# Four weight maxima: from small TensorE products to small transfers through DRAM

**Trace summary.** The page is one execution under the profiler, slowest core; times in us unless marked ns, Lnnn a source line. Parts: engine busy times, 40 slices in busy tenths (PEclk is TensorE's granted clock), DMA queues, the critical chain, the costliest instruction groups (busy, mean ns, idle before and its releaser), DMA issues.

```text
span 563.5 us, 12006 instructions
## 1 busy us (share of the span) xinstructions
PE 555.2 (99%) x4484; PEld 435.6 (77%) x4484; DVE 435.2 (77%) x742; ACT 297.2 (53%) x570; POOL 234.1 (42%) x214
## 2 busy tenths in 40 slices
PE   9999999999999999999999999999999999999997
PEld 5899988666666666666566668888888888888886
DVE  2446789799785878878776889899887889785656
ACT  1345667555864526554346555756555466545442
POOL 2657982277520034423586633346223252231002
PEclk9999999999999999999999999999999999999999
DMA  7999893000055448996385561324931627435302
GB/s 243 340 371 369 316 346 86 2 20 1 19 80 182 173 128 227 238 262 198 113 252 148 99 208 53 126 71 114 216 131 67 206 85 204 111 126 169 114 1 76
DMA packets 83962, 88.65 MB, mean 157 GB/s; under 512 B 39994, under 2 KB 66370, under 8 KB 83268
## 3 DMA queue, kind: packets, MB, share of 16 engines
q1 hardware_dynamic: 81556, 83.14, 49.7%
q10 hardware_dynamic: 1872, 3.21, 1.6%
q0 software_dynamic: 480, 1.57, 0.9%
HBM read 65.09 MB, written 13.64 MB: 140 GB/s over the span
## 4 chain that ended last, share of the span: by engine, by line
PE 84%; DVE 11%; issue 2%; DMA 2%; ACT 1%; SPq 0%; POOL 0%; DVEq 0%; ACTq 0%; POOLq 0%
PE bank L818 34%; PE bank L921 19%; PE bank L839 16%; PE bank L617 3%; PE bank L587 2%; PE bank L628 2%; PE bank L694 2%; DMA arena<-w 2%; DVE arena L1731 1%; PE bank L638 1%; DVE arena L1662 1%; PE bank L600 1%; DVE arena L1477 1%; PE bank L762 1%; PE bank L945 1%
## 5 line engine op out<-in xcount | busy, mean ns | idle before, releaser
L818 PE MATMUL bank<-arena 128*128 128x256 f16 x2016 | 255.6, 273 | 1.5 <-DVE arena L1785 0.5
L818 PEld LDWEIGHTS bank<-arena 128*128 128x128 f16 x2016 | 196.1, 98 | 52.3 <-DVE arena L1785 1.5
L839 PE MATMUL bank<-arena 128*128 128x512 f16 x576 | 143.9, 379 | 0.1
L921 PE MATMUL bank<-arena 128*128 128x256 f16 x966 | 120.3, 273 | 0.0
L921 PEld LDWEIGHTS bank<-arena 128*128 128x128 f16 x966 | 94.5, 98 | 10.9
L839 PEld LDWEIGHTS bank<-arena 128*128 128x128 f16 x576 | 56.1, 98 | 43.3 <-issue 0.4
L2258 POOL TENSOR_TENSOR arena<-arena 128x256 f32<-128x256 f32 x23 | 20.9, 909 | 135.0 <-DVE arena L1889 129.7
L1863 DVE TENSOR_TENSOR arena<-arena 128x512 f16<-128x512 f32 (+1 forms) x70 | 55.2, 841 | 18.6 <-ACT arena L1290 18.6
L1210 ACT ACTIVATE arena<-arena 128x512 f16<-128x512 f32 x48 | 30.2, 629 | 46.4 <-DVE arena L1785 43.7
L1290 ACT ACTIVATE arena<-arena 128x512 f16<-128x512 f32 (+1 forms) x94 | 50.2, 572 | 1.8 <-DVE arena L1878 1.6
L1731 DVE SCALAR_TENSOR_TENSOR arena<-arena 128x512 f16<-128x512 f32 x48 | 36.0, 750 | 14.4 <-ACT arena L1210 14.4
(11 more groups left out here) (149 smaller groups left out, 818.3 us busy)
## 6 DMA issues: line engine op xcount, KB each, us to landing
arena<-fold_dram SPq DMA_DIRECT2D x24, 896.0 KB, 4.7
arena<-w SPq DMA_DIRECT2D x48, 256.0 KB, 5.7
arena<-w SPq DMA_DIRECT2D x24, 512.0 KB, 6.0
arena<-attn SPq DMA_DIRECT2D x15, 512.0 KB, 6.1
fold_dram<-arena SPq DMA_DIRECT2D x8, 896.0 KB, 4.9
arena<-attn SPq DMA_DIRECT2D x4, 1024.0 KB, 9.6
out<-arena SPq DMA_DIRECT2D x12, 256.0 KB, 5.8
x_near<-arena ACTq DMA_DIRECT2D x6, 256.0 KB, 6.1
```

Source lines behind the costliest of these rows:

```text
L818: last = nc.tensor.matmul(bank_, wst[:, i, wx, w, kt, :], xs[s % 2][:, x, ux, :, kt, :], start=not started and k == 0, stop=k == 5, skip_g ...
L839: last = nc.tensor.matmul(ops[t][:], hT[n % 2][:, half, hx, t * P:(t + 1) * P], wdn[:, i, wx, half * DM:(half + 1) * DM], start=first and ...
L921: last = nc.tensor.matmul(acc[q][:, HT * t:HT * t + HT], block_[:, P * t:P * t + P], wd2[:, m % 4, wx, SHARE_W[q], :], start=i == 0 and t ...
```

**Timings so far.**

- median of 3 runs: 564.3 us
- the profiled execution: 565.33 us, span 563.5 us, granted TensorE clock 0.999
- busy, share of span: TensorE: 555.2 us, 99%
- VectorE: 435.2 us, 77%
- ScalarE: 297.2 us, 53%
- GpSimd: 234.1 us, 42%
- small products, L788 (8 matmuls) and L793 (8 matmuls): 1.5 us and 1.5 us busy
- transfers of 256 KB from the weights, issue to landing: 5.7 us
- transfers of 512 KB from the weights, issue to landing: 6.0 us

**Computes.**

```python
def _moe_ref(x, w_ch1, w_ch2):
    X = np.fft.fft(np.fft.fft(x, axis=1), axis=2)
    u = x + np.real(X).astype(np.float32)
    mu = np.mean(u, axis=-1, keepdims=True)
    var = np.mean((u - mu) ** 2, axis=-1, keepdims=True)
    un = (u - mu) / np.sqrt(var + 1e-06)
    return (u + np.maximum(un @ w_ch1, 0.0) @ w_ch2).astype(np.float32)

def _moe2_ref(x, g_ln, w_ch1, w_ch2):
    mu = np.mean(x, axis=-1, keepdims=True)
    var = np.mean((x - mu) ** 2, axis=-1, keepdims=True)
    xn = (x - mu) / np.sqrt(var + 1e-06) * g_ln
    return (x + np.maximum(xn @ w_ch1, 0.0) @ w_ch2).astype(np.float32)

def reference(**kwargs):          # arguments sorted by prefix: moe_, moe2_, the rest
    attn_out = _attn_ref(**attn_kwargs)          # (2, 8, 768, 64)
    x = np.ascontiguousarray(attn_out.transpose(0, 2, 1, 3)).reshape(B, S, H * D)
    x = _moe_ref(x=x, **moe_kwargs)
    return _moe2_ref(x=x, **moe2_kwargs)
```

**Patch.** For the second weight, for the fourth with the gain, and for the third, the column or columns of `wmax` are written to a small DRAM tensor (128 or 256 values of 4 bytes) and read back so that every partition receives all values; one VectorE reduction (`all_maxima`) then gives `wall`. The second's two transfers are on the sync queue, the others' on ScalarE's, which waits in its program for what each transfer needs. The read-back of the second lands in `ones`, which nothing else uses by then. The third's `largest_of_all` stands earlier (pair 17, after the second VectorE sum), its `power_of_two` too; `power_of_two(4)` and `out_scale(1)` stand later. The first weight is handled as before.

```diff
--- before.py
+++ after.py
@@ -223,6 +223,7 @@
         raw4 = [part(177 * KB, SLOT), part(g2_at, SLOT)]
         sum4, spread4 = ring[0], part16(96 * KB, 2, 7, HT)
         raw3, sum3 = [raw4[0], ring[1], raw4[1]], [ring[0], ring[2], ring[3]]
+        spread_tops = part(181 * KB, 2 * P)
         loose, raw_max = part16(177 * KB, SLOT), ring[1]
         sum1 = [part((24 + 4 * c) * KB, SLOT) for c in range(6)] + raw4
         corner, corner16 = part(138 * KB, HT), part16(139 * KB, 2, HT)
@@ -238,6 +239,7 @@
         powrow_bank, kcol_bank = bank[4], bank[5]
 
         pow_dram = nc.dram_tensor("pow_dram", [H, PITCH], F32).ap()
+        tops_dram = nc.dram_tensor("tops_dram", [3, 2 * P], F32).ap()
         fold_dram = nc.dram_tensor("fold_dram", [SLOTS, P, 2 * 7 * HT], F16).ap()
         x_near, x_far = ([nc.dram_tensor(f"x_{name}{b}", [S // 2, DM], F32).ap() for b in range(B)]
                          for name in ("near", "far"))
@@ -256,6 +258,7 @@
         w_chunk_in = [[sem(f"w{m}_in{c}") for c in range(SLOTS)] for m in range(2)]
         fold_in, wmax_in = w_chunk_in[0][0:4], w_chunk_in[0][4:8]
         w3_in, w4_in, w3max_in = w_chunk_in[1][0:3], w_chunk_in[1][3:5], w_chunk_in[1][5]
+        tops_out, tops_in = w_chunk_in[1][6:8]
         zeroed, st_mul, ex_done = sem("zeroed"), sem("st_mul"), sem("ex_done")
         qd_done, kd_done = sem("qd_done"), sem("kd_done")
         qk_done, mask_done, kv_done, pv_done = sem("qk_done"), sem("mask_done"), sem("kv_done"), sem("pv_done")
@@ -312,6 +315,23 @@
             eng.dma_start(to.rearrange("p (h n) -> p h n", h=2), w2_view[m][c]).then_inc(done, 16)
 
 
+        def send_maxima(eng, k):
+
+            lo, n = ((1, 1), (3, 2), (2, 1))[k]
+            eng.wait_ge(wmax_done, (2, 4, 5)[k])
+            eng.dma_start(tops_dram[k, 0:n * P].rearrange("(p m) -> p m", m=n), wmax[:, lo:lo + n]).then_inc(tops_out, 16)
+
+        def fetch_maxima(eng, k):
+
+            n = (1, 2, 1)[k]
+            eng.wait_ge(tops_out, 32 + 16 * k)
+            if k == 0:
+                eng.wait_ge(wb_done, 1)
+            if k == 2:
+                eng.wait_ge(wall_done, 4)
+            eng.dma_start((ones, spread_tops, spread_tops)[k][:, 0:n * P],
+                          bass.AP(tops_dram.tensor, 2 * P * k, [[0, P], [1, n * P]])).then_inc(tops_in, 16)
+
         def mirrored(v, n):
 
             return bass.AP(v.tensor, v.offset + DM - 1, [v.ap[0], [DM, 2], [-1, n]])
@@ -333,12 +353,6 @@
 
         def tiles2(v):
             return v.rearrange("p (t n) -> p t n", t=2)
-
-        def turns(hi):
-            return {3: 4, 5: 3}.get(hi, hi)
-
-        def scales(hi):
-            return {3: 5, 5: 4}.get(hi, hi)
 
         def flips(s, n):
 
@@ -449,6 +463,8 @@
                              pieces[n % 4].rearrange("p x t f -> p (x t f)"),
                              transpose=True).then_inc(flip_done[n % 4], 16)
 
+            send_maxima(sp, 0)
+            fetch_maxima(sp, 0)
             sp.wait_ge(fix_done, B)
             sp.dma_start(grow, bass.AP(g_row.tensor, 0, [[0, P], [1, DM]])).then_inc(grow_in, 16)
             for n in range(7):
@@ -754,8 +770,6 @@
                     pe.wait_ge(de_done, j - 1)
                 if j == 1:
                     pe.wait_ge(zeroth_out, 1)
-                if j == 3:
-                    pe.wait_ge(top_done, 2)
                 banks = bank[4 + 2 * (j % 2):6 + 2 * (j % 2)]
                 for sin in (1, 0):
                     for dc in range(2):
@@ -784,12 +798,12 @@
 
             def spread_rows(lo, hi, to=spare):
 
-                pe.wait_ge(wmax_done, scales(hi))
+                pe.wait_ge(wmax_done, hi)
                 nc.tensor.matmul(to[0:hi - lo, 384:512], wmax[:, lo:hi], ident, start=True, stop=True).then_inc(row_done, 1)
 
             def spread_back(lo, hi, to=spare):
 
-                pe.wait_ge(top_done, scales(hi))
+                pe.wait_ge(top_done, hi)
                 nc.tensor.matmul(to[:, 300:300 + hi - lo], ones[0:hi - lo, :], wtop[0:hi - lo, 0:hi - lo],
                                  start=True, stop=True).then_inc(wb_done, 1)
 
@@ -856,7 +870,6 @@
                     late_features(LATE[n], 1)
                 if n == 0:
                     pe.wait_ge(ev_done, NT)
-                    spread_back(1, 2)
                 pe.wait_ge(z11_out, n)
                 pe.wait_ge(z12_out, n)
                 product(n, chain[1 - n % 2], A12, B21, False, p2_done)
@@ -874,25 +887,16 @@
                     down(n - 1, 1, 1)
                 pe.wait_ge(p7_out, n + 1)
                 product(n, seventh[:, 0:HT], A22, T4, True, p4_done)
-                if n == TOPS4:
-                    spread_rows(3, 5)
-                if n == TOPS3:
-                    spread_rows(2, 3)
                 if before:
                     down(n - 1, 1, 2)
                 pe.wait_ge(u2_out, n + 1)
                 product(n, a, S1, T1, True, p5_done)
                 if n == 0:
-                    pe.wait_ge(wall_done, 2)
                     middle_row(1)
                 if before:
                     down(n - 1, 1, 3)
                     down(n - 1, 0, 0)
                     down(n - 1, 0, 1)
-                if n == TOPS4:
-                    spread_back(3, 5)
-                if n == TOPS3:
-                    spread_back(2, 3)
                 pe.wait_ge(z22_out, n + 1)
                 product(n, a, S4, B22, True, p3_done)
                 if before:
@@ -996,8 +1000,6 @@
             pe.wait_ge(fix_done, 1)
             for k in range(KT):
                 turn(k)
-                if k == 2:
-                    spread_rows(1, 2, bank[6])
             features(3)
 
             for n in range(SEVEN):
@@ -1138,11 +1140,6 @@
 
                 act.wait_ge(sp_done, B)
                 nc.scalar.activation(mid[0:1, :], spare[0:1, 0:FQ], ACT.Copy).then_inc(mid_out, 1)
-
-            def second_wall():
-
-                act.wait_ge(wb_done, 2)
-                nc.scalar.activation(wall[:, 1:2], spare[:, 300:301], ACT.Copy).then_inc(wall_done, 1)
 
             def deviation(s):
 
@@ -1220,8 +1217,6 @@
                 act.wait_ge(p1_done, n + 1)
                 act.wait_ge(z11_out, n)
                 nc.scalar.activation(p1, a, ACT.Copy, scale=H_SCALE).then_inc(p1_out, 1)
-                if n == 0:
-                    second_wall()
                 if n in LATE:
                     q_rows(LATE[n])
                 act.wait_ge(p7_done, n + 1)
@@ -1233,6 +1228,10 @@
                     q_rows(4)
                 for c in LARGEST4_ACT.get(n, ((),) * 3)[0]:
                     largest_magnitude(c)
+                if n == TOPS4:
+                    send_maxima(act, 1)
+                if n == TOPS3:
+                    fetch_maxima(act, 2)
                 if prep is not None:
                     if (s, i) in ((1, 2), (2, 1)):
                         deviation(prep)
@@ -1243,6 +1242,8 @@
                 nc.scalar.activation(u2, a, ACT.Copy, scale=H_SCALE).then_inc(u2_out, 1)
                 if n == 3:
                     deviation(1)
+                if n == TOPS4:
+                    fetch_maxima(act, 1)
                 if prep is not None and s != GROUPS:
                     for k in X_SECOND[late].get(i, ()):
                         x_hi(prep, k)
@@ -1251,6 +1252,8 @@
                 for c in W3_CHUNK.get(n, ()):
                     up_hi(1, c)
                 hidden_hi(n, 1)
+                if n == TOPS3 - 1:
+                    send_maxima(act, 2)
                 if n in W4_CHUNK:
                     seven_hi(W4_CHUNK[n])
                 if n == 4:
@@ -1492,9 +1495,9 @@
             def tops(lo, hi, frm=spare):
 
                 n = hi - lo
-                dve.wait_ge(row_done, turns(hi))
+                dve.wait_ge(row_done, hi)
                 nc.vector.tensor_reduce(top[0:n, :], frm[0:n, 384:512], AX.X, ALU.max).then_inc(og_done, 1)
-                dve.wait_ge(og_done, turns(hi))
+                dve.wait_ge(og_done, hi)
                 nc.vector.tensor_scalar(wtop[0:n, 0:n], ident[0:n, 0:n], top[0:n, 0:1], None,
                                         ALU.mult).then_inc(top_done, n)
 
@@ -1521,8 +1524,16 @@
 
             def walls(lo, hi, frm=spare):
 
-                dve.wait_ge(wb_done, turns(hi))
+                dve.wait_ge(wb_done, hi)
                 nc.vector.tensor_copy(wall[:, lo:hi], frm[:, 300:300 + hi - lo]).then_inc(wall_done, hi - lo)
+
+            def all_maxima(k):
+
+                lo, n = ((1, 1), (3, 2), (2, 1))[k]
+                dve.wait_ge(tops_in, 32 + 16 * k)
+                frm = (ones, spread_tops, spread_tops)[k]
+                nc.vector.tensor_reduce(wall[:, lo:lo + n], frm[:, 0:n * P].rearrange("p (q m) -> p m q", m=n),
+                                        AX.X, ALU.max).then_inc(wall_done, n)
 
             def power_of_two(m):
 
@@ -1584,7 +1595,7 @@
                 other = winv[:, 1:2]
                 if m == 1:
```

(32 more changed lines are left out.)

**After the run.** Change in run time: +1.6%.

The kernel with the change takes 573.13 us (median of 4 runs, 570.47 to 575.06); the kernel before, run beside it, 564.4 us. The ratio is 1.0158, with a 95% interval of 1.0131 to 1.0185: slower by 1.6%, about 9 us. The profiled execution took 575.06 us with a span of 573.2 us, against 565.33 and 563.5 before.

What follows compares the result with a forecast made beforehand. TensorE, busy for 99% of the span, was taken to bound the kernel from pair 0 on; savings of 1.0 (pair 18), 0.6 (pair 10) and 0.6 us (pair 0) sum to 2.2 us, giving 562.1 us, range 560.6 to 564.0.

Steps and rivals of the forecast that it cites:

- The step that failed: Small transfers lie off the path if they land in a few microseconds; reductions stand behind sums that TensorE needs first.
- The strongest way to the other side: Pairs 0, 10, 18: small transfers take about 6 us each, 2 to 3 us of TensorE stalls, 566 us; slower: chance 0.07.
- ScalarE's hole in pair 10: ScalarE's idle time before its hidden values, 3.53 us in pair 18, the same in pair 10, holds its write wait.
- The gain of 2.2 us: Total saving claimed from taking six small products and three TensorE waits out of order: 1.0 + 0.6 + 0.6 us.
- where I counted 1.0 us: Pair 18: delays of 0.28, 0.31 and 0.31 us around the turn and spreading vanish; with broken overlap 1.0 us saved.
- where I counted 0.6: Around pair 0: two waits and two slots make 1.2 us; 0.6 us counted, since VectorE is the next limit.
- the 0.6 counted: Pair 10: the maximum was known in time, so only the two slots of small products go, 0.6 us saved.
- the reductions themselves and the moved scale computations cost nothing: Reductions stand behind sums TensorE needs first; moving the two scale computations costs nothing that is waited for.

**Why the prediction was wrong.**

The prediction said 562.1 us; the kernel takes 573.13 us, 1.6% slower. (A pair is one of the 48 steps of the two blocks; pair 0 is the first.)

- **The step that failed** was the sentence that the transfers lie off the path if they land in a few microseconds, with the one that the reductions stand behind the sums that TensorE needs first. They don't land so soon: the write of 128 values of 4 bytes takes 7.5 us and its read-back 4.7 us in pair 0, 12.3 us from the issue of the one to the landing of the other, 9.9 us in pair 10 and 15.2 us in pair 18. And in pair 0 VectorE's reduction stands behind the first of three sums only: 8.5 us after the issue of the write VectorE was there, waited 3.84 us, and the last two sums and with them TensorE (3.90 us) came late. **The main cause of the result is this wait for a round trip that is longer than the work ahead of its use**; 6.5 of the 10.8 us that the profiled execution loses from pair 0 to 20 are lost there, in pairs 0 and 1. With only the second weight's maximum sent through DRAM (pair 0) the kernel was 0.55% slower, with only the third's 0.49%, with only the fourth's and the gain's 0.33%; the sum is 1.4 of 1.6%. With transfers of the same size and form but nobody waiting, it was as fast as before (ratio 1.0006). Most of the write's length comes from its form: a lone write of that form in an almost idle system took 7.6 us, the same 512 bytes as one row 1.1 us. I had the row that warns, 5.7 us for transfers of 256 KB, and took small ones for quicker. The Trainium skill ("DMA: Bandwidth & Descriptors", section "Anatomy of one DMA") gives about 2 us as the fixed cost of one DMA, measured on GpSimd's path. By that figure the round trip would be an estimate of 4 us and hidden; the row, the block and the read (1.1, 1.6 and 2.8 us) lie around it, the column of 4-byte pieces (7.6 us) does not.
- **The strongest way to the other side** was named with its mechanism, ScalarE and VectorE held by transfers of 6 us each, and priced at 566 us. In pair 0 that was the right mechanism, given too small a weight and too small a size. Missing was what a stall does after it ends: after 3.9 us of standing in pair 0, TensorE ran at a granted clock of 0.50 (1.2 GHz) until 5.4 us after its restart, and twelve matmuls took 2.74 us instead of 1.48. Over pairs 0 and 1 the kernel lost 6.5 us, more than the stall itself.
- **In pair 18** the same idea has the place right and the path mostly wrong. ScalarE was held 2.55 us for the write, which cost TensorE 0.16 us; VectorE was held 5.30 us for the read, which came back as 0.95 us of TensorE's waiting in pair 19. TensorE's longest wait there (1.61 us; 2.88 us with only the third weight's maximum through DRAM) is for a copy that ScalarE makes behind a store of 896 KB, and this store took 5.9 us (6.8 us) from issue to landing instead of 5.1. With the small read moved behind it, it took 5.1 us again. That the read in flight beside the store makes it late is likely; it is not shown by itself.
- **ScalarE's hole in pair 10** was indeed long enough, its wait there cost nothing visible. But pair 10 has another path that I had not read: VectorE waits for a load of the third weight in front of a sum. It waited 2.12 us before, 5.25 us after, and 6.81 us in a long execution of the fourth's part alone with its read-back moved to the end of the pair. Moving that one operation behind the sums took the long executions away (from seven of ten at a clock of 0.997 or less to none of twelve, on two chips on which the kernel before had 0 of 31 and 1 of 23). That these come from the wait is shown. That the small write makes the load late is likely, not settled: four such writes with nobody waiting gave long executions in 5 of 12, against 1 of 17 before, but one write and one read as bare traffic gave 1 of 10, and a kernel with no small transfer in that pair (only the third's maximum through DRAM, read back later) waited 3.9 us for the same load and lost 2.9 us from pair 9 to 13, as much as the whole change did.
- **The gain of 2.2 us** was there in part for TensorE, and was lost to the next wait. With the read-backs of all three moved later the kernel ran at 1.0012 of before (0.9979 to 1.0046), still with a wait of 1.73 us in pair 1 for the second's round trip, so the full gain was never seen by itself. In pair 18, where I counted 1.0 us, TensorE did come 1.15 us earlier when the read-back was moved, and then waited 1.17 us at the end of the pair: ScalarE's next copy stands behind the store of 896 KB, issued at 277.5 us and landed at 282.57 us with or without the change. The slot was not the limit of that pair. In pair 0, from the first turn of the activations to the first copy, 6.2 to 6.6 us passed with the second's maximum through DRAM and 6.5 to 6.9 us with TensorE's way, 0.3 us on average, where I counted 0.6. The 0.44 us that I read there as TensorE waiting for VectorE was a wait of the weight load; the matmuls had no gap. In pair 10, 0.8 us were won from pair 9 to 13 in a short execution of the fourth's part alone, against the 0.6 counted, but the same stretch varies by 3 us between executions.
- That the reductions themselves and the moved scale computations cost nothing held: a reduction took 0.27 to 0.42 us, and its only wait is that for its data.

**What to carry to other kernels.**

Before a value goes through DRAM, price the round trip by the form of its pieces, not by its bytes: one element from each partition was the slowest form tried (7.6 us, against 1.1 us as one row), and the wait belongs where at least 12 to 15 us of other work stand between issue and use. Small products on a saturated TensorE look like pure cost, but a slot pays only if no other wait in the same pair ends later; find the next limit (here a store that must land) before the saving is counted, and follow a stall to the instruction that ends it, since a wait that shows beside it may have ended earlier. And in an engine that runs at its peak, count a stall of 3 to 4 us about one and a half times, since the clock falls behind it (3.15 us of standing cost 4.8 us, 4.15 us cost 6.0).

**What the runs showed of the hardware that was not expected.**

- A write from SBUF to DRAM of 128 x 4 bytes: 7.1 to 8.0 us in idle stretches, 7.0 to 10.3 us under load; of 128 x 8 bytes under load: 5.3 to 8.1 us. 128 x 64 bytes: 2.9 us. 128 x 512 bytes: 1.6 us. 1 x 512 bytes: 1.1 us. A read of 512 bytes into each of 128 partitions: 2.8 us alone, 3.0 to 10.3 us in the kernels here.
- The granted clock fell to 0.50 around or behind stalls of TensorE of 1.7 to 4.2 us (seven places), in three of them only 1.1 to 1.6 us after TensorE ran again, and stayed there for 3.4 us in five places and for 6.8 us in two. After stalls of 1.3, 1.6, 1.6 and 1.7 us in other places it did not fall.
- The same load (two transfers of 256 KB) was waited for 2.1 to 3.9 us without a small write beside it and 2.3 to 6.8 us with one; in the longest case it landed together with the small write, which was issued 0.8 us behind it.
